# Inverse norms in four operations ahead of the third gram eviction, and SP's count of the first two experts ahead of the third's loads

## The diff under test

In attention the square root now takes a scale of 0.25 and a bias of 1e-30, so that it gives half the norm; the maximum is dropped, the Newton step that follows becomes two fused operations between two reciprocals, and these four operations go ahead of the third gram eviction. One small memset on GpSimd writes the bias. In the expert stage SP waits for the weights of experts 0 and 1 and counts them, and only then waits for the first gather and issues the loads of expert 2.

```diff
+            nc.gpsimd.memset(tiny[:], 1e-30).then_inc(tiny_set_up, 1)
             nc.gpsimd.memset(kn[:, :, :, D:HALF], 0.0).then_inc(pool_set_up, 1)
...
                 act.wait_ge(sum_done, s + 1)
+                if s == 0:
+                    act.wait_ge(tiny_set_up, 1)
                 if s >= 1:
                     act.wait_ge(norm_done, s)
-                nc.scalar.activation(nrm[:, 1, :], nrm[:, 0, :], ACT.Sqrt).then_inc(root_done, 1)
+                nc.scalar.activation(nrm[:, 1, :], nrm[:, 0, :], ACT.Sqrt, bias=tiny[:, 0:1], scale=0.25).then_inc(root_done, 1)
...
                 dve.wait_ge(root_done, s + 1)
                 if s >= 2:
                     dve.wait_ge(kst_done, s - 1)
-                nc.vector.tensor_scalar(nrm[:, 2, :], nrm[:, 1, :], 1e-30, None, ALU.max).then_inc(newton, 1)
-                dve.wait_ge(newton, s * 5 + 1)
-                nc.vector.reciprocal(inv, nrm[:, 2, :]).then_inc(newton, 1)
-                dve.wait_ge(newton, s * 5 + 2)
-                nc.vector.tensor_tensor(inv, inv, nrm[:, 0, :], ALU.mult).then_inc(newton, 1)
-                dve.wait_ge(newton, s * 5 + 3)
-                nc.vector.tensor_tensor(inv, inv, nrm[:, 2, :], ALU.add).then_inc(newton, 1)
-                dve.wait_ge(newton, s * 5 + 4)
-                nc.vector.tensor_scalar(nrm[:, 2, :], inv, 0.5, 1e-6, ALU.mult, ALU.add).then_inc(newton, 1)
-                dve.wait_ge(newton, s * 5 + 5)
+                nc.vector.reciprocal(inv, nrm[:, 1, :]).then_inc(newton, 1)
+                dve.wait_ge(newton, s * 3 + 1)
+                nc.vector.scalar_tensor_tensor(inv, nrm[:, 0, :], 0.25, inv, ALU.mult, ALU.mult).then_inc(newton, 1)
+                dve.wait_ge(newton, s * 3 + 2)
+                nc.vector.scalar_tensor_tensor(nrm[:, 2, :], inv, 1e-6, nrm[:, 1, :], ALU.add, ALU.add).then_inc(newton, 1)
+                dve.wait_ge(newton, s * 3 + 3)
                 nc.vector.reciprocal(inv, nrm[:, 2, :]).then_inc(norm_done, 1)
...
                 merge(t, 4)
+                inverse_norms(t + 2)
                 gram(t + 1, 2)
                 base(t + 1, 0)
                 state(t - 1)
                 gram(t + 1, 3)
                 merge(t, 5)
-                inverse_norms(t + 2)
                 base(t + 1, 1)
                 merge(t, 6)
...
             for e in range(BUFS - 1):
                 load(e)
-            sp.wait_ge(gathered, 16)
-            load(BUFS - 1)
             for e in range(NE):
+                if e == BUFS - 1:
+                    sp.wait_ge(gathered, 16)
+                    load(e)
                 if e == BUFS:
                     sp.wait_ge(routed, 1)
```

More of the change, by code:

```diff
@@ L79, in attention @@
         spare = sb("spare_a", [128, G * H])
+        tiny = sb("tiny", [128, 1])
         bv = sb("bv", [128, G * DM])
@@ L107, in attention @@
             sem(n) for n in ("ah_done", "al_done", "base_done", "baseT_ready", "baseT_out"))
-        pool_set_up, low_set_up, high_set_up = sem("pool_set_up"), sem("low_set_up"), sem("high_set_up")
+        pool_set_up, low_set_up, high_set_up, tiny_set_up = sem("pool_set_up"), sem("low_set_up"), sem("high_set_up"), sem("tiny_set_up")
         y_ready, yh_out, p_ready, p_out, pt_ready, pt_out = (sem(n) for n in ("y_ready", "yh_out", "p_ready", "p_out", "pt_ready", "pt_out"))
```

## The program it belongs to

```python
def _attn_ref(q, k, v, beta):                     # (4, 8, 768, 48) each, beta (4, 8, 768)
    k_n = k / (np.linalg.norm(k, axis=-1, keepdims=True) + 1e-06)
    state = np.zeros((B, H, D, D), dtype=np.float32)
    for t in range(S):
        y[:, :, t] = einsum('bhd,bhde->bhe', q[:, :, t], state)
        v_old = einsum('bhde,bhd->bhe', state, k_n[:, :, t])
        state = state + beta_t * einsum('bhd,bhe->bhde', k_n[:, :, t], v[:, :, t] - v_old)

def _moe_ref(x, w_in, w_out):                     # 3072 tokens, 384 -> 2048 -> 384
    r = np.maximum(x @ w_in, 0.0)
    return (r * r) @ w_out

def _moe2_ref(x, w_skip, w_gate, w1, w2):         # 8 experts, 384 -> 1024 -> 384
    do_compute = x @ w_skip > 0
    xc = x[do_compute]; logits = xc @ w_gate; e_idx = argmax(logits)
    for e in range(E):
        y[e_idx == e] = gate_w * (np.maximum(xc[e_idx == e] @ w1[e], 0.0) @ w2[e])
    out[do_compute] = xc + y                      # other rows: out = x
```

## Where the time went without the edit

| | |
|---|---|
| median of 3 runs | 1052.78 us |
| the profiled execution's own time | 1054.95 us |
| its span in the profile | 1053.1 us |
| busy: PE, PEld | 954.0 us (91%), 816.8 us (78%) |
| busy: DVE, ACT, POOL | 597.0 us (57%), 490.2 us (47%), 287.3 us (27%) |
| granted TensorE clock, mean | 0.965 |
| granted clock, 787 to 831 us | 0.50 |
| PE busy, 34 to 301 us (attention) | 252.75 of 267 us |
| PE busy, 787 to 831 us (start of the experts) | 4.42 of 44 us |
| PE busy, 831 to 1053 us (loop over the tiles) | 211.09 of 222 us |

### One profiled run, no edit

One profiled execution on the slowest core, in us unless ns is written; L12 is line 12 of the kernel. 1 busy time (PEld: TensorE's weight loads), 2 busy tenths in 40 slices (PEclk: granted clock), 3 DMA queues, 4 the chain that ended last, 5 costly groups with the idle time before them and its releaser, 6 DMA issues. The chain is left out here.

```text
span 1053.1 us, 23791 instructions
## 1 busy us (share of the span) xinstructions
PE 954.0 (91%) x8819; PEld 816.8 (78%) x8820; DVE 597.0 (57%) x1121; ACT 490.2 (47%) x874; POOL 287.3 (27%) x263
## 2 busy tenths in 40 slices
PE   5689999999999699999999999999961499999996
PEld 3578888888888588888888888888850388888986
DVE  6567777777776376544545445454446145445443
ACT  3466666666667465434434444344330133333332
POOL 5656666666654000000000000000000122322322
PEclk9889999999999999999999999999995699999999
DMA  5112233223211589466675675756549977771260
GB/s 146 47 47 77 78 77 77 78 78 74 64 34 33 152 281 309 173 250 210 209 239 179 229 242 206 244 205 213 214 153 388 341 265 277 267 276 38 73 230 13
DMA packets 97271, 178.69 MB, mean 170 GB/s; under 512 B 7866, under 2 KB 66546, under 8 KB 97200
## 3 DMA queue, kind: packets, MB, share of 16 engines
q1 hardware_dynamic: 93968, 170.33, 48.4%
q0 software_dynamic: 2944, 6.75, 1.9%
q10 hardware_dynamic: 288, 0.61, 0.2%
HBM read 111.14 MB, written 68.92 MB: 171 GB/s over the span
## 5 line engine op out<-in xcount | busy, mean ns | idle before, releaser
L963 DVE TENSOR_TENSOR g<-r 128x512 f32<-128x512 f32 x96 | 66.4, 692 | 177.1 <-ACT r L901 176.8
L901 ACT ACTIVATE r<-bank_d 128x512 f32<-128x512 f32 x96 | 57.4, 598 | 211.1 <-PE bank_d L1012 211.1
L1365 POOL MEMSET xg<- 128x393 f32 x1 | 0.4, 427 | 453.6 <-POOLq L756 453.6
L1010 PE MATMUL bank_d<-xh,wi_l 128*128 128x512 f32 x288 | 114.8, 399 | 8.3 <-DVE wi_l L945 8.3
L1010 PE MATMUL bank_d<-gh,wo_l 128*128 128x512 f32 x288 | 112.9, 392 | 0.0
L1011 PE MATMUL bank_d<-xl,wi_h 128*128 128x512 f32 x288 | 112.8, 392 | 0.0
L1012 PE MATMUL bank_d<-xh,wi_h 128*128 128x512 f32 x288 | 112.6, 391 | 0.0
L1011 PE MATMUL bank_d<-gl,wo_h 128*128 128x512 f32 x288 | 112.3, 390 | 0.0
L1012 PE MATMUL bank_d<-gh,wo_h 128*128 128x512 f32 x288 | 112.2, 390 | 0.0
L335 ACT ACTIVATE P<-bank_a 128x512 f16<-128x512 f32 x120 | 66.8, 600 | 86.1 <-PE bank_a L612 86.1
L465 DVE TENSOR_TENSOR yh<-bank_a,ch 128x512 f16<-128x512 f32 x144 | 92.4, 682 | 21.8 <-PE bank_a L594 21.8
(11 more groups left out here) (184 smaller groups left out, 2178.2 us busy)
## 6 DMA issues: line engine op xcount, KB each, us to landing
er<-w SPq DMA_DIRECT2D x48, 512.0 KB, 5.2
w_high<-eh SPq DMA_DIRECT2D x48, 512.0 KB, 2.7
w_low<-el SPq DMA_DIRECT2D x48, 512.0 KB, 3.9
w1h<-w_high SPq DMA_DIRECT2D x8, 1536.0 KB, 7.2
w1l<-w_low SPq DMA_DIRECT2D x8, 1536.0 KB, 10.6
w2h<-w_high SPq DMA_DIRECT2D x8, 1536.0 KB, 15.0
w2l<-w_low SPq DMA_DIRECT2D x8, 1536.0 KB, 18.8
x_rows<-row SPq DMA_DIRECT2D x24, 196.5 KB, 3.3
```

The source lines that it names most:

```text
L901: nc.scalar.activation(r[:, f % 2], bank[:, f % 4, :], ACT.Relu).then_inc(r_done, 1)
L963: nc.vector.tensor_tensor(g[:, f % 2], r[:, f % 2], r[:, f % 2], ALU.mult).then_inc(g_done, 1)
L1010: mm(dst, al, bh, start=first, stop=False)
```

## On the chip

New time over old: 1.0065, so slower.

The changed kernel took 1060.59 us, median of four runs (1056.56 to 1064.21), against 1053.38 us for the kernel before (four runs). The ratio is 1.0065, with a 95% interval of 1.0038 to 1.0093: slower, where 1042.4 us had been forecast. The profiled execution is the fastest of the four (1056.56 us, span 1054.8). So the two profiled executions differ by only 1.7 us (spans 1054.8 and 1053.1), the medians by 7.2.

The account below looks back on a forecast made before the run. The prediction took the expert stage's start to be bound by SP, whose count stood behind the third expert's loads. 1052.8 - 9.8 (expert stage) - 0.6 (attention) = 1042.4 us, range 1038.5 to 1046.0.

Parts of the forecast that it names:

- the base (about 0.6) near 166.1, and the merge starts where it did: Attention: ah ends near 165.4, VectorE's second base takes about 0.6 us more, the merge still starts at 166.12; nothing counted per step.
- The 0.6 us that was counted as a gain in attention: Attention: 0.6 us gained in all from the keys' slightly earlier start and the first step.
- The delay of the evictions: Attention, rival: later gram evictions hold the merge chain up 1.0 us in each of 12 steps, giving 1055 us; slower 0.03.
- SP's count: Expert stage start: counting experts 0 and 1 before expert 2's loads starts the first product 11.0 us earlier; 9.8 reach the end.
- third gather: Expert stage: it shares the queues with the third expert's weights; 1.2 us taken off the gain for that wait.
- The later tiles: Expert stage: all later slots follow in TensorE's order, so 9.8 us of the earlier start reach the end.

## Afterwards

### Why the prediction was wrong

**The main cause.** The change made the kernel slower because VectorE's second base lost its start to GpSimd's normalised keys. Before, the keys had to wait for the inverse norms, which stood right ahead of the base on VectorE, so the base always started first. With the norms early, the keys need only the end of GpSimd's own operation ah, which is also what the base waits for. The keys start 0.07 to 0.09 us earlier in each of eleven steps, and the base then takes 1.95 us in place of 0.63: in the step read it comes to its end 0.55 us after the keys' first operation has ended (170.14 against 169.59). The merges of the triangular inverse stand behind the base. With one added wait that lets the base go first, the attention part of the change went from 1062.4 to 1053.6 us, and the whole change from 1060.6 to 1052.7.

**The failed step: "the base (about 0.6) near 166.1, and the merge starts where it did".** The forecast counted nothing per step of attention: the later base was to end just in time for the merge behind it. It had read in the trace of before that a small VectorE operation of 1.36 us was waiting for GpSimd, and moved it to a time when GpSimd is idle. It did not ask what GpSimd would do next once the norms no longer held it back. Its 0.6 us for the base was measured where the base starts ahead of the keys. With the base held, the merge came 0.82 us later in the step, and a step took 27.69 us in place of 26.88. The 0.6 us that was counted as a gain in attention did not show.

The Trainium skill, page "SBUF — State Buffer", section "Who interferes with whom", states that a VectorE instruction with two SBUF inputs contends with a GpSimd instruction that reads SBUF, that the ports they share are an exclusive lock, and that the order of issue decides which of the two blocks. The traces agree: the base, with both inputs in SBUF, took 0.63 us when first and 1.95 when second, and the keys' first operation 1.79 when second and 1.49 when first.

**The delay of the evictions, named as the way to the slow side.** It is real, but smaller than the 1.0 us a step that was feared. The four operations put the third gram eviction 0.87 us later and TensorE's next gram 0.58 us. With the base put first, a step took 27.18 us; with the four operations back at their old place, where no eviction is delayed and the base goes first without a wait, it took 26.60. So the place costs about 0.58 us a step, and the kernel took 1053.6 us in the one case and 1047.2 in the other. The shorter form itself is a gain, 26.60 against 26.88 us a step and 5.9 us in all; the place lost it. The lost start of the base comes on top with 0.51 us a step (27.69 less 27.18). Between the traces of the whole change without and with the added wait, 2.2 us of it had gathered at the fourth norm sum (the sum of squares that marks a step), 4.1 came in the eight steps to the last one, and 1.0 between that and the first load of the experts: 7.3 us, near the 7.9 by which the medians differ.

**SP's count: the mechanism was right, its size 4.0 us and not 9.8.** The forecast let the first product start 11.0 us earlier, took 1.2 us off for the third gather, and let the rest reach the end. With this hunk alone the kernel took 1049.1 us against 1053.1. In the traces of before and after, the first product did come 11.06 us closer to the first tile's transposition (13.34 to 2.28). Two things took most of it back:

- The trace that was read had a long wait: 12.45 us, against 9.71 to 9.78 in the three other traces with the old order of SP. About 2.7 us thus belonged to that execution. Those three have the changed attention; no second trace of the kernel before shows how often it waits so long.
- The later tiles did not simply follow. From the first product to the end of the span it took 222.2 to 222.5 us in the four traces with the old order, 226.4 in the changed kernel and 227.0 with SP's new order alone. Two waits make up most of that. Experts are counted from 0. SP now waits for expert 1's weights before it issues expert 2's: in the changed kernel the issue stands 6.25 us after the first gather, where it had been at once, and TensorE later waits 2.16 us for expert 2. The third gather shares the queues with those loads and TensorE waits 1.54 us for it, where 1.2 had been forecast. With the loads moved ahead of expert 1's count, the wait for expert 2 went and the kernel took 1047.0 us.

In those three traces the first product stands 10.61 to 10.69 us behind the first tile's transposition. Against 2.28 that is worth some 8.4 us; less the 4.7 us by which the way to the end is longer with SP's new order alone, 3.7 are left, near the 4.0 measured. On top of the attention part it was worth less: 1.8 us as changed (1062.4 to 1060.6, medians of four runs each, and those of the whole change spread over 7.7 us) and 0.9 with the base first. In the trace of the latter, TensorE waited 2.97 us for expert 2, the product behind that wait ran in part at 1.2 GHz (mean granted clock 0.71) and took 5.84 us in place of 4.31, and the way from the first product to the end took 229.8 us. How much of this is a true interaction of the two parts stays open.

### What to carry to other kernels

When an operation is moved earlier, look at what it had been holding back: a late result can serve as an order between two engines that nobody wrote down. A shorter form and a new place are two changes, and here the one gained what the other lost; each should be tried alone. Two operations on VectorE and GpSimd that the same event releases, and of which one holds up the other as here, should be given an order by a wait, with the one on the critical path first. And a wait that a change is to remove should be read in more than one trace, and followed to the next resource that it delayed.

### What the runs showed of the hardware that was not expected

While GpSimd's ah was running, VectorE's reciprocal with one SBUF input took its usual 0.24 us, and the fused operation behind it, with two SBUF inputs and the same 128x16 elements, took 1.08 us, up to 0.03 us past ah's end; without GpSimd at work it takes 0.18. The number of SBUF inputs does not settle it alone: in the kernel before, the maximum that opens the inverse norms, with one SBUF input, took 1.36 us under ah, where another tensor_scalar of the same size took 0.17 with GpSimd idle. The merges, with one input from PSUM, took 1.27 us for their two beside the keys' second operation on GpSimd, and 1.29 with GpSimd idle (before, at 72.14 us).
